# Attention heads: queries and keys loaded by feature and split on GpSimd, the values' product in three passes with a row of sums

## The edit

The host passes queries and keys transposed, features on the first axis and all 64 features stored twice, so that a plain load puts them on 128 partitions; TensorE's transposes of queries and keys, and the copies and subtractions that followed them on ScalarE and VectorE, are gone (of the removed functions the diff shows the first line only; their bodies stand above). GpSimd makes the high parts of both in one pass and the two low parts in one pass each, two heads ahead of their use. The scale of -1/8 moves from the queries to the bias step, and the cumulative sums are stored with the opposite sign and 8 times as large. The probabilities' transposes go round three PSUM banks in place of two. The values' product runs high by high, high by low and low by high in three passes on weights of 66 columns (64 features, a column of ones and a column of zeros), where it ran two passes on weights of 128 columns (both parts side by side) and then added the two halves of the result; the part boundary moves from query 256 to 64. The ones column gives the sum of each row, so the exponential no longer accumulates it; ScalarE copies the product from PSUM and VectorE reads the sums after its transposes.

```diff
-PARTS = (0, 2 * P, S)
-MOST = max(PARTS[1], S - PARTS[1])
+PARTS = (0, D, S)
+DV = D + 2
 HALF = S // 2
 ROW = S - P
 SCALE = 1.0 / 8.0
+UNSCALE = 8.0
...
-            def load_q(u):
...
-            def load_k(u):
...
-            def load_last(u):
...
+            def load_qk(u, p):
+                waits_apart(sp, (qk_lo_done, 2 * (u - 1)))
+                for a, src in enumerate((q, k)):
+                    sp.dma_start(qk_raws[p][:, a], src[bass.ds(u, 1)].rearrange("a p s -> (a p) s")).then_inc(qk_loaded[p], 16)
...
-                if exists(u + 2):
-                    load_last(u + 2)
                 if exists(u + 1):
                     load_v(u + 1)
+                if exists(u + 3):
+                    load_qk(u + 3, 1 - p)
                 if exists(u + 2):
                     load_sums(u + 2, p)
-                if exists(u + 3):
-                    load_q(u + 3)
                 if not first:
                     store_head(*before(m, p))
-                if exists(u + 3):
-                    load_k(u + 3)
...
-                pool.tensor_tensor(v2[:, :, 0, :], v_raw[:], one[:].unsqueeze(2).to_broadcast([P, QT, D]), ALU.mult).then_inc(v_hi_done, 1)
+                pool.tensor_tensor(v2[:, :, 0, 0:D], v_raw[:], one[:].unsqueeze(2).to_broadcast([P, QT, D]), ALU.mult).then_inc(v_hi_done, 1)
                 pool.wait_ge(v_hi_done, u + 1)
-                pool.tensor_tensor(v2[:, :, 1, :], v_raw[:], v2[:, :, 0, :].bitcast(F32), ALU.subtract).then_inc(v_split, 1)
+                pool.tensor_tensor(v2[:, :, 1, 0:D], v_raw[:], v2[:, :, 0, 0:D].bitcast(F32), ALU.subtract).then_inc(v_split, 1)
+            def split_scores(u):
+                p = u % 2
+                waits_apart(pool, (qk_loaded[p], 32 * (u // 2) + 32), (scores_done, QT * (u - 1)))
+                pool.tensor_scalar(qk_his[p][:, :, 0:S], qk_raws[p][:], 1.0, 1.0, ALU.mult, ALU.mult).then_inc(qk_hi_done, 1)
+                pool.wait_ge(qk_hi_done, u + 1)
+                pool.tensor_tensor(qk_his[p][D:P, 0, 0:S], qk_raws[p][D:P, 0], qk_his[p][D:P, 0, 0:S].bitcast(F32), ALU.subtract).then_inc(qk_lo_done, 1)
+                pool.wait_ge(qk_lo_done, 2 * u + 1)
+                pool.tensor_tensor(k_los[p][:], qk_raws[p][:, 1], qk_his[p][:, 1, 0:S].bitcast(F32), ALU.subtract).then_inc(qk_lo_done, 1)
...
+            for u in range(2):
+                split_scores(u)
             for u in range(HEADS):
                 if u == HEADS - 1:
                     inverse_root(0)
                 split_values(u)
+                if u + 2 < HEADS:
+                    split_scores(u + 2)
...
-            def transpose_q(m, p):
...
+            pe.wait_ge(ones_done, 1)
+            def scores(m, p, i):
                 u = 2 * m + p
-                waits_apart(pe, (q_loaded, 16 * u + 16), (l_lo_done, u))
-                bank = up[0][0:D, :].rearrange("d (n t) -> d t n", t=QT - 1)
-                for t in range(QT - 1):
-                    last = nc.tensor.transpose(bank[:, t], q_raw[:, t], ident)
-                last.then_inc(qt_done, 1)
-            def transpose_k(m, p):
...
-            def transpose_last(m, p):
...
-            def scores(m, p, i):
-                u = 2 * m + p
-                q2, k_hi, k_lo = (a[p] for a in (q2s, k_his, k_los))
+                q2, k_hi, k_lo = qk_his[p][:, 0], qk_his[p][:, 1], k_los[p]
                 if i == 0:
-                    pe.wait_ge(q_lo_done, u + 1)
-                    pe.wait_ge(k_lo_done, u + 1)
-                    pe.wait_ge(l_lo_done, u + 1)
+                    pe.wait_ge(qk_lo_done, 2 * u + 2)
...
             def transpose_probs(m, p, i):
                 u = 2 * m + p
-                waits_apart(pe, (exp_done, QT * u + i + 1), (pt_lo_done, QT * u + i - (0, 2, 1, 1, 1)[i]))
-                r, bank = rows(i), pt_bank(i)
+                waits_apart(pe, (exp_done, QT * u + i + 1), (pt_lo_done, QT * u + i + 1 - tiles_since(p, i)))
+                r, bank = rows(i), pt_bank(p, i)
                 for c in range(i + 1):
                     last = nc.tensor.transpose(bank[:, c * r:(c + 1) * r], prob_of(i)[0][0:r, c * P:(c + 1) * P], ident[0:r, 0:r])
                 last.then_inc(pt_done, 1)
                     wait(pe, x_head_done, u)
                 else:
-                    pe.wait_ge(ot_sum_done, 2 * u + 1)
+                    pe.wait_ge(ot_copied, 2 * u + 1)
                 begin, end = PARTS[a:a + 2]
                 tiles = -(-end // P)
                 for c in range(tiles):
                     lo, hi = max(c * P, begin), end
-                    for pt in (pt_his[p], pt_los[p]):
-                        last = nc.tensor.matmul(ps_x[:, lo - begin:end - begin], v2[:, c].rearrange("p a d -> p (a d)"),
-                                                pt[:, c * ROW + lo:c * ROW + hi], start=(c == 0 and pt is pt_his[p]),
-                                                stop=(c == tiles - 1 and pt is pt_los[p]))
+                    bank = ps_x[0:DV, lo - begin:end - begin]
+                    high, low = (pt[:, c * ROW + lo:c * ROW + hi] for pt in (pt_his[p], pt_los[p]))
+                    nc.tensor.matmul(bank, v2[:, c, 0], high, start=(c == 0), stop=False)
+                    nc.tensor.matmul(bank, v2[:, c, 0], low, start=False, stop=False)
+                    last = nc.tensor.matmul(bank, v2[:, c, 1], high, start=False, stop=(c == tiles - 1))
                 last.then_inc(ot_done, 1)
             def transpose_out(m, p):
                 u = 2 * m + p
-                waits_apart(pe, (ot_sum_done, 2 * u + 2))
+                waits_apart(pe, (ot_copied, 2 * u + 2))
                 for t in range(QT):
-                    last = nc.tensor.transpose(ps_x[:, t * D:(t + 1) * D], ot_sum[:, t * P:(t + 1) * P], ident[0:D, 0:D])
+                    last = nc.tensor.transpose(ps_x[:, t * DV:(t + 1) * DV], ot[:, t * P:(t + 1) * P], ident[0:DV, 0:DV])
                 last.then_inc(ox_done, 1)
...
             def head_alone(m, p, first=False, more=True, final=False):
                 transpose_probs(m, p, 0)
                 scores(m, p, 3)
                 transpose_probs(m, p, 1)
-                if not final:
-                    transpose_last(*after(m, p))
                 scores(m, p, 4)
                 if not first:
                     times_values(*before(m, p), 1)
                 transpose_probs(m, p, 2)
-                if more:
-                    transpose_q(*second(m, p))
                 if not final:
                     scores(*after(m, p), 0)
                 transpose_probs(m, p, 3)
                 if not first:
                     transpose_out(*before(m, p))
                 transpose_probs(m, p, 4)
-                if more:
-                    transpose_k(*second(m, p))
                 if not final:
                     scores(*after(m, p), 1)
...
-            def q_high(m, p):
...
-            def k_high(m, p):
...
-            def last_high(m, p):
...
             def exponential(m, p, i):
                 u, w = 2 * m + p, width(i)
                 at, least = prob_of(i)
                 act.wait_ge(biased_done, QT * u + i + 1)
-                if i == 0:
-                    wait(act, sum_eps_done, u - 1)
-                nc.scalar.activation(at[:, 0:w], at[:, 0:w], ACT.Exp, bias=least, scale=-1.0,
-                                     accum_out=row_sum[:, p, i:i + 1]).then_inc(exp_done, 1)
+                nc.scalar.activation(at[:, 0:w], at[:, 0:w], ACT.Exp, bias=least, scale=-1.0).then_inc(exp_done, 1)
             def probs_high(m, p, i):
                 act.wait_ge(pt_done, QT * (2 * m + p) + i + 1)
                 r = rows(i)
                 nc.scalar.activation(pt_of_queries(pt_his[p], i),
-                                     pt_bank(i)[:, 0:(i + 1) * r].rearrange("p (c r) -> p c r", r=r), ACT.Copy)\
+                                     pt_bank(p, i)[:, 0:(i + 1) * r].rearrange("p (c r) -> p c r", r=r), ACT.Copy)\
                     .then_inc(pt_hi_done, 1)
-            def out_low(m, p, a):
...
+            def out_copy(m, p, a):
+                u = 2 * m + p
+                act.wait_ge(ot_done, 2 * u + a + 1)
+                if a == 0:
+                    wait(act, ox_done, u)
+                nc.scalar.activation(ot[:, PARTS[a]:PARTS[a + 1]], ps_x[0:DV, 0:PARTS[a + 1] - PARTS[a]], ACT.Copy).then_inc(ot_copied, 1)
             def head_alone(m, p, first=False, more=True, final=False):
                 probs_high(m, p, 0)
                 if not first:
-                    out_low(*before(m, p), 0)
+                    out_copy(*before(m, p), 0)
                 exponential(m, p, 2)
                 probs_high(m, p, 1)
-                if not final:
-                    last_high(*after(m, p))
                 exponential(m, p, 3)
                 if not first:
-                    out_low(*before(m, p), 1)
+                    out_copy(*before(m, p), 1)
                 probs_high(m, p, 2)
-                if more:
```

(88 more changed lines are left out.)

89 lines of the change are left out of this document (7 added, 82 removed).

## What the kernel has to compute

```python
def _attn_ref(q, k, v, s):
    scale = 1.0 / np.sqrt(D)
    scores = scale * np.matmul(q, k.transpose(0, 1, 3, 2))
    causal = np.triu(np.ones((S, S), dtype=bool), k=1)
    cum = np.cumsum(np.maximum(s, 0.0), axis=-1)
    bias = -(cum[:, :, :, None] - cum[:, :, None, :])
    scores = np.where(causal, -1000000000.0, scores + np.minimum(bias, 0.0))
    scores = scores - np.max(scores, axis=-1, keepdims=True)
    attn = np.exp(scores)
    attn = attn / (np.sum(attn, axis=-1, keepdims=True) + 1e-09)
    return np.matmul(attn, v)

def _moe_ref(x, g_ln, w_ch1, w_ch2):
    xn = (x - mu) / np.sqrt(var + 1e-06) * g_ln
    return x + np.maximum(xn @ w_ch1, 0.0) @ w_ch2

def _moe2_ref(x, U, V, w_ch1, w_ch2):
    u = x + (x.transpose(0, 2, 1) @ U @ V).transpose(0, 2, 1)
    return u + np.maximum(u @ w_ch1, 0.0) @ w_ch2
```

## Where the time went without the edit

| | before |
|---|---|
| time, median of 3 | 1118.64 us (1114.46 to 1119.11) |
| span of the profiled execution | 1115.6 us |
| PE busy | 1053.2 us (94%), 6936 instructions |
| DVE (VectorE) busy | 810.8 us (73%), 1732 |
| ACT (ScalarE) busy | 556.7 us (50%), 1265 |
| POOL (GpSimd) busy | 339.2 us (30%), 377 |
| chain that ended last | PE 89%, ACT 3%, DVE 3%, issue 2% |

### One profiled run, no edit

How to read it: one execution, slowest core, us unless ns; L and a number is a source line. 1 busy time by engine, 2 the same in 40 slices (tenths; PEclk the granted TensorE clock), 3 DMA queues, 4 the chain that set the end, 5 groups by cost and what they waited for, 6 DMA issues and landing times.

```text
span 1115.6 us, 21040 instructions
## 1 busy us (share of the span) xinstructions
PE 1053.2 (94%) x6936; PEld 933.7 (84%) x6936; DVE 810.8 (73%) x1732; ACT 556.7 (50%) x1265; POOL 339.2 (30%) x377
## 2 busy tenths in 40 slices
PE   6788888888898999999999999999999999999998
PEld 5677777777786898889888888888988888989887
DVE  6899999999458768867867867976865866765532
ACT  5788888887434344444444434543423432433321
POOL 1154443212106424333424232333332323332100
PEclk9999999999799999999999999999999999999999
DMA  5745545445251321322231342432142233223141
GB/s 156 231 120 133 124 121 131 124 120 156 64 154 57 114 76 57 106 85 77 76 113 58 101 164 98 153 116 89 57 134 99 71 97 112 84 86 113 58 125 46
DMA packets 156260, 118.71 MB, mean 106 GB/s; under 512 B 86496, under 2 KB 131552, under 8 KB 156192
## 3 DMA queue, kind: packets, MB, share of 16 engines
q1 hardware_dynamic: 156192, 117.80, 35.4%
HBM read 98.82 MB, written 18.95 MB: 106 GB/s over the span
## 4 chain that ended last, share of the span: by engine, by line
PE 89%; ACT 3%; DVE 3%; issue 2%; DMA 1%; SPq 1%; POOL 0%; ACTq 0%; DVEq 0%; POOLq 0%
PE ps_up L752 9%; PE ps_up L754 9%; PE ps_up L753 9%; PE ps_acc L799 6%; PE ps_acc L798 6%; PE ps_acc L800 6%; PE ps_s L799 5%; PE ps_s L798 5%; PE ps_s L800 5%; PE ps_x L682 5%; PE ps_s L652 3%; PE ps_pt L663 3%; ACT prob L929 2%; PE ps_up L663 2%; PE ps_up L628 2%
## 5 line engine op out<-in xcount | busy, mean ns | idle before, releaser
L752 PE MATMUL ps_up<-z,w 128*128 128x256 f32 x896 | 255.5, 285 | 4.7 <-DVE z L1272 3.7
L754 PE MATMUL ps_up<-z,w 128*128 128x256 f32 x896 | 254.4, 284 | 0.0
L753 PE MATMUL ps_up<-z,w 128*128 128x256 f32 x896 | 254.3, 284 | 0.0
L564 POOL TENSOR_TENSOR w_f<-raw 128x256 f32<-128x256 f32 x64 | 69.1, 1080 | 411.2 <-DMA raw<-in_moe_w_ch 404.2
L752 PEld LDWEIGHTS ps_up<-z,w 128*128 128x128 f32 x896 | 171.8, 192 | 10.6 <-DVE z L1272 4.1
L753 PEld LDWEIGHTS ps_up<-z,w 128*128 128x128 f32 x896 | 172.1, 192 | 5.1
L754 PEld LDWEIGHTS ps_up<-z,w 128*128 128x128 f32 x896 | 172.5, 192 | 0.0
L798 PE MATMUL ps_acc<-w_hi,h 128*128 128x512 f32 x320 | 127.1, 397 | 1.9 <-DVE x_res L1298 1.9
L799 PE MATMUL ps_acc<-w_lo,h 128*128 128x512 f32 x320 | 127.1, 397 | 0.0
L800 PE MATMUL ps_acc<-w_hi,h 128*128 128x512 f32 x320 | 126.2, 395 | 0.0
L1094 ACT ACTIVATE h<-cs 128x768 fp32r<-128x768 f32 x64 | 54.1, 846 | 125.7 <-DVE cs L1385 125.7
(11 more groups left out here) (170 smaller groups left out, 2646.7 us busy)
## 6 DMA issues: line engine op xcount, KB each, us to landing
raw<-in_moe_w_ch SPq DMA_DIRECT2D x80, 512.0 KB, 3.6
ncum_b<-ncum_dram SPq DMA_DIRECT2D x32, 288.0 KB, 3.5
x_in<-x_dram SPq DMA_DIRECT2D x18, 512.0 KB, 4.2
k_raw<-in_k SPq DMA_DIRECT2D x64, 128.0 KB, 2.5
u_dram<-x_in SPq DMA_DIRECT2D x9, 512.0 KB, 2.8
q_raw<-in_q SPq DMA_DIRECT2D x32, 128.0 KB, 3.1
v_raw<-in_v SPq DMA_DIRECT2D x32, 128.0 KB, 2.2
w_f<-in_moe_w_ch SPq DMA_DIRECT2D x4, 1024.0 KB, 8.3
```

Of the source, the lines that this page charges most:

```text
L564: pool.tensor_tensor(to[:, I5, 1], a21, a22, ALU.add).then_inc(s1_done, 1)
L752: nc.tensor.matmul(bank, w_hi, z_hi, start=(start and c == 0), stop=False, skip_group_check=True)
L753: nc.tensor.matmul(bank, w_hi, z_lo, start=False, stop=False, skip_group_check=True)
L754: last = nc.tensor.matmul(bank, w_lo, z_hi, start=False, stop=(stop and c == 1), skip_group_check=True)
```

## Measured

The kernel now needs 0.88% more time.

The kernel after takes 1127.52 us (1125.22 to 1129.63), the kernel before in the same comparison 1117.93: ratio 1.0088, 95% interval 1.0065 to 1.011. It is slower by 9.6 us, where 24 us less had been forecast.

A forecast was written before the change was run, and what follows sets the result against it. The prediction took VectorE to bound heads before, and GpSimd 16 of them after: 16 x 6.4 + 16 x 8.6 = 240 us against 265, 25 us saved, 1 lost at the start, giving 1094 us, range 1077 to 1109.

The forecast's parts named there:

- VectorE bounds a head: Attention, 32 heads of 8.28 us: VectorE, busy 37.35 of 40 us, sets each head; it loses about 2.7 us a head.
- the head of 6.4 us: Attention: with 5.0 us left on VectorE, 5.7 on TensorE, 4.8 on ScalarE and dependences, a head takes about 6.4 us.
- as even: Values' product on TensorE: three passes move more columns with fewer weight rows, taken as no change in time.
- about 1.5 us: TensorE, per head: saved by dropping four key transposes, four query transposes and one of the last rows.
- the bound of those 16 heads: GpSimd in the 16 heads with second weights: up to 8.9 us of work, so it bounds them; taken as 8.6.
- at most 2.1: GpSimd's one-input pass on queries and keys, 1152 columns: at most 2.1 us a head.
- splits of over 5.5 us on GpSimd: Sign of a slower kernel: new splits above 5.5 us a head make GpSimd bound every head; 1140 us at 6.2; slower 0.06.

## Looking back

### Why the prediction was wrong

**The main cause.** The time did not fall because a head is set by a chain through three engines: the second part of the values' product on TensorE, ScalarE's copy of it, two high parts and an exponential, then TensorE's transposes of tile 4 (the last 64 queries). The change lengthened this chain from 4.54 to 4.83 us and shortened the rest of TensorE's head by as much, from 3.75 to 3.44. And the time rose because TensorE's granted clock fell to half, 1.2 GHz, in eleven stretches of 3.4 us. Ten steady heads so hit take 9.6 to 9.9 us, the others 8.2 to 8.3; before, every steady head took 8.36. Giving TensorE 12 useless products a head in its wait kept the clock at 2.4 GHz and took 16.0 us off (1127.5 to 1111.5), more than the whole loss of 9.6.

**"VectorE bounds a head", at 93% busy.** The forecast of 24 us less took the busiest engine as the bound and shortened the head, to 6.4 us, by what that engine loses. Wrong, and the step that failed first. VectorE went from 93% to 62% and undisturbed heads from 8.36 to 8.2 us; with the new product alone in the old kernel VectorE lost 6.6 of the 37.4 us of work that it had in 40 and the heads grew to 8.9 and 9.1. The trace before showed it: TensorE stood 1.08 us before the transposes of tile 4 for ScalarE's exponential, which stood in program order behind the copy of the product. Three engines at 87 to 93% shared one chain. So the head of 6.4 us, made from the work left per engine "with dependences", had no ground. Nor is this chain the only one of its length: with ScalarE's and TensorE's work on tiles 2 and 4 moved ahead of the product, the wait of 1.1 us was gone, but the heads took 7.95 to 8.4 us and the kernel 1115.5, because VectorE then waited for the cumulative sums to land.

**The three-pass product "as even".** Wrong by its size and more by its place. At full clock its two parts took 0.20 and 2.16 us, the two-pass ones 0.48 and 1.33: 0.55 us more, and the second part, on the chain, 0.83 more. Products of 320 columns start 0.14 to 0.15 us apart with 128 weight columns (103.17, 103.32, 103.47, 103.61) and 0.14 with 66 (235.44, 235.58, 235.72), so fewer weight columns bought next to nothing. With the new product alone in the old kernel the time was 1139.7 us, +22. The Trainium skill, page "TensorE: Matmul & The Clock Gate", section "Back-to-back issue gap", puts the gap of a single product at the columns over 2.4 GHz and some 2.5 ns more. Worked out from it for 320 columns, an estimate is 0.136 us; the trace's 0.14 to 0.15 lies close above it.

**The transposes of queries and keys, "about 1.5 us" of TensorE.** Over-sized: by starts they took 0.36, 0.41 and about 0.08 us, 0.85 together. With 0.55 more for the product TensorE gained 0.3 us a head, not 1.5.

**GpSimd, "the bound of those 16 heads".** The forecast gave it 8.6 us in the 16 heads where it also splits the second layer's weights. The sizes were right: 1.42 and 1.43 us for the low parts against 1.41, 1.15 for the one-input pass against "at most 2.1", 8.2 us full in 16 heads. As bound it was wrong: in every head it starts on the values 0.14 us after TensorE's product has ended, and with its second weights spread over all heads the kernel took 1125.6 us, no more than 2 us less. It begins to count only below 8.2: with the new loads, the old product and the clock held, spreading them took the time from 1103.9 to 1096.3 us. The Trainium skill, page "GPSIMD Engine Reference", section "Elementwise — side-by-side cycle accounting", lays the dearer two-input pass to one read port shared by both operands. The trace agrees that two inputs are dearer, 2.5 ns an element against 1.0 for one; the port itself no run here shows.

**The clock.** A term that the forecast put at nothing, as the trace before had it at full speed in every steady head; it cost 1.6 us in each head hit. With the new loads alone, 13 of 28 heads took 9.3 to 9.4 us against 7.7 undisturbed, and the kernel 1117.7, no gain; with the same 12 extra products it took 1103.9. The falls came where the transposes of queries and keys are gone; with the new product alone none came in the steady heads. What exactly decides them stays open: by the rows TensorE's busy share hardly differs, 7.12 of 8.32 us in a full-clock head after and 7.28 of 8.36 before (columns: PE, PEld, DVE, ACT, POOL busy; clock; DMA share; GB/s):

```profile
98.97:107.33 8.36, 7.28 (x61) 6.28 (x60) 7.78 (x25) 7.19 (x22) 3.75 (x5) 1.00 0.47 125
```

The way in which I said the kernel could be slower, splits of over 5.5 us on GpSimd, had nothing to do with it: they took 4.1.

### What to carry to other kernels

Where several engines are 85 to 95% busy and none full, look for the wait that all share before summing what an engine loses; here it was one row, the wait before tile 4, and 6.6 of VectorE's 37.4 us of work in 40 taken off beside it, with a longer product on it, gave a slower kernel. Expect a second chain close behind the first. A profile's releaser can be the wrong one: compare the start with the end of each thing waited for; a lag that is the same in every head (here 0.14 us) names the right one. Price a product by its moving columns as starts in the trace space them, and by whether another engine waits for its last one. Work taken from TensorE can cost its clock: read the granted clock head by head, and hold an idle stretch with spare products before judging the rest.

### What the runs showed that was not expected

- Extra TensorE work made kernels faster twice: 1127.5 to 1111.5 us and 1117.7 to 1103.9 us, at 12 products of 128 columns a head.
- The falls of the clock kept to a pattern with the heads: with the loads alone, from the fifth head on, each 9.3 us head was followed by one of 7.7.
- A load's place in the one queue counted: moving the sums' load from before the stores of a head's output to behind them cost 29 us (1110.4 to 1139.4), about half of it by the clock, as estimated from the granted clock.
- Put first in a head's part of a queue that runs round, a load went out later: 2.7 us after the keys' load in place of 0.7.
